# The mixing output one step behind its input, with the input's result in PSUM bank 0 behind the transposes

### Which function is being tuned?

```python
def _attn_ref(q, k, v):                      # q, k, v: 4 x 8 x 576 x 64
    ...
    out_d = sm_attn(q_d, k_d, v_d)           # softmax attention on means of 4 tokens (144 groups)
    out_up = np.repeat(out_d, factor, axis=2)
    mask = np.abs(pos[:, None] - pos[None, :]) < factor
    ...                                      # softmax attention of each token to its 7 neighbours
    return (out_up + out_local).astype(np.float32)

def _moe_ref(x, U, V, w_ch1, w_ch2):         # x: 4 x 576 x 512, U: 576 x 32, V: 32 x 576
    xt = x.transpose(0, 2, 1)
    h = xt @ U @ V                           # the mixing over tokens
    u = x + h.transpose(0, 2, 1)
    ch = np.maximum(u @ w_ch1, 0.0) @ w_ch2  # 512 -> 2048 -> 512
    return (u + ch).astype(np.float32)

def _moe2_ref(x, w_in, conv_w, w_out):       # 512 -> 1024, conv of 3 taps over tokens, gate, -> 512
    h = np.maximum(x @ w_in, 0.0)
    ...
    gate = 1.0 / (1.0 + np.exp(-conv_out))
    return (h * gate @ w_out).astype(np.float32)
```

### Which lines change?

In the 16 steps PE now runs the transposes of pair n-2, then mix_down of pair n-4, then both mix_ups of pair n-5. The mix_down result moves to bank 0, so mix_down waits until DVE has subtracted the maxima of this step's local scores, which stand in that bank. ACT copies the transposed probabilities ahead of the local exponentials, and rounds the mix_down result between the pooled exponentials. DVE takes the sums and reciprocals first, then add_mix of the first half of pair n-5, the residual of pair n-4, the pooling of the next pair's q and k (pool_qk, L848), and only then add_mix of the second half. The token transposes still wait for that second half. The tail rounds and what follows them are shifted by one pair in the same way.

```diff
--- before.py
+++ after.py
@@ -225,10 +225,10 @@
             return pl[:, n % RING, :].rearrange("p (i h k) -> p i h k", i=NI, h=2)
 
         def z_ps(n):
-            return ps[:, 7 if n < NP - 2 else 6, 384:512]
+            return ps[0:COPIES * RANK, 0 if n < NP - 4 else 7 if n < NP - 2 else 6, 384:512]
 
         def u_ps(n, s):
-            bank = {(NP - 2, 0): 7, (NP - 1, 0): 5, (NP - 1, 1): 7}.get((n, s), 4)
+            bank = {(NP - 3, 0): 7, (NP - 2, 0): 7, (NP - 1, 0): 5, (NP - 1, 1): 7}.get((n, s), 4)
             return ps[:, bank, 0:TN]
 
         def h_ps(m, n):
@@ -442,6 +442,8 @@
                 pe.wait_ge(qk_loaded[r], 16 * (n // RING + 1))
                 if n >= 1:
                     pe.wait_ge(lsub_ready, n)
+                if n >= 5:
+                    pe.wait_ge(zlo_ready, n - 4)
                 for h in range(2):
                     t.matmul(sl[:, h, :, :], idb[:], mask[:], start=True, stop=False, skip_group_check=True)
                 for i in range(NI):
@@ -525,7 +527,10 @@
                 pe.wait_ge(xq_ready, n + 1)
                 if n == 0:
                     pe.wait_ge(um_loaded, 16)
-                pe.wait_ge(pair_stored, min(n + 2, NP))
+                if n < NP - 4:
+                    pe.wait_ge(lsub_ready, n + 5)
+                else:
+                    pe.wait_ge(pair_stored, min(n + 2, NP))
                 if n == NP - 1:
                     pe.wait_ge(zlo_ready, n)
                 for blk in range(TB):
@@ -582,40 +587,46 @@
             def output_step(n):
 
                 if n >= 2:
+                    mix_down(n - 2)
+                if n >= 3:
                     pe.wait_ge(plt_ready, n + 1)
-                    mix_up(n - 2, 0)
+                    mix_up(n - 3, 0)
                 second_transposes(n)
+                if n >= NP - 2:
+                    pe.wait_ge(zlo_ready, n - 1)
                 local_output(n)
-                if n >= 2:
-                    pe.wait_ge(u_stored, 2 * (n - 2) + 1)
-                    mix_up(n - 2, 1)
+                if n >= 3:
+                    pe.wait_ge(u_stored, 2 * (n - 3) + 1)
+                    mix_up(n - 3, 1)
                 pooled_output(n)
 
             for n in range(NP):
                 local_scores(n)
                 pooled_scores(n)
-                if n >= 4:
-                    mix_down(n - 4)
                 if n >= 2:
                     transposes(n - 2)
-                if n >= 2:
                     output_step(n - 2)
-                if n >= 4:
-                    pe.wait_ge(u_stored, 2 * (n - 4) + 2)
+                if n >= 5:
+                    pe.wait_ge(u_stored, 2 * (n - 5) + 2)
                 if n >= 3:
                     tokens(n - 3)
 
 
             pe.wait_ge(lsub_ready, NP)
+            pe.wait_ge(zlo_ready, NP - 4)
             hidden(0, 0)
             for n in (NP - 2, NP - 1):
-                mix_down(n - 2)
                 transposes(n)
                 output_step(n)
-                pe.wait_ge(u_stored, 2 * (n - 2) + 2)
+                pe.wait_ge(u_stored, 2 * (n - 3) + 2)
                 tokens(n - 1)
                 hidden(0, n - NP + 3)
+            pe.wait_ge(pair_stored, NP)
+            mix_up(NP - 3, 0)
+            pe.wait_ge(xq_ready, NP - 1)
+            mix_up(NP - 3, 1)
             mix_down(NP - 2)
+            pe.wait_ge(u_stored, 2 * NP - 4)
             tokens(NP - 1)
             hidden(0, 3)
             mix_up(NP - 2, 0)
@@ -746,14 +757,14 @@
                 a.activation(h_hi[:, m % 4, 0:TILES[tile]], h_ps(m, TILES[tile]), ACT.Relu).then_inc(hhi_ready, 1)
 
             for n in range(NP):
+                if n >= 2:
+                    copy_transposed(n - 2)
+                local_exponentials(n)
+                pooled_exponentials(n, 0)
                 if n >= 4:
                     round_z(n - 4)
                 if n >= 2:
-                    copy_transposed(n - 2)
-                local_exponentials(n)
-                if n >= 2:
                     copy_second(n - 2)
-                pooled_exponentials(n, 0)
                 pooled_exponentials(n, 1)
                 if n >= 2:
                     copy_pooled_output(n - 2)
@@ -764,8 +775,8 @@
                     round_x(0, (n - NP + KC,))
             for n in (NP - 2, NP - 1):
                 relu(0, n - NP + 2)
+                copy_transposed(n)
                 round_z(n - 2)
-                copy_transposed(n)
                 copy_second(n)
                 copy_pooled_output(n)
                 copy_tokens(n - 1)
@@ -927,14 +938,15 @@
             for n in range(NP):
                 local_maxima(n)
                 pooled_maxima(n)
+                local_reciprocals(n)
+                if n >= 5:
+                    add_mix(n - 5, 0)
                 if n >= 4:
                     residual_z(n - 4)
-                    add_mix(n - 4, 0)
-                local_reciprocals(n)
-                if n >= 4:
-                    add_mix(n - 4, 1)
                 if n + 1 < NP:
                     pool_qk(n + 1)
+                if n >= 5:
+                    add_mix(n - 5, 1)
                 pooled_reciprocals(n)
                 if n >= 2:
                     store_pair(n - 2)
@@ -944,13 +956,15 @@
             for n in (NP - 2, NP - 1):
                 residual_h(0, n - NP + 2)
                 residual_z(n - 2)
-                add_mix(n - 2, 0)
-                add_mix(n - 2, 1)
+                add_mix(n - 3, 0)
+                add_mix(n - 3, 1)
                 store_pair(n)
             residual_h(0, 2)
+            add_mix(NP - 3, 0)
+            add_mix(NP - 3, 1)
             residual_z(NP - 2)
+            residual_h(0, 3)
             add_mix(NP - 2, 0)
-            residual_h(0, 3)
             residual_z(NP - 1)
             add_mix(NP - 2, 1)
             add_mix(NP - 1, 0)
```

### Where does the old version spend its time?

The page is one execution under the profiler, slowest core; times in us unless marked ns, Lnnn a source line. Parts: engine busy times, 40 slices in busy tenths (PEclk is TensorE's granted clock), DMA queues, the critical chain, the costliest instruction groups (busy, mean ns, idle before and its releaser), DMA issues.

```text
span 764.7 us, 12097 instructions
## 1 busy us (share of the span) xinstructions
PE 740.4 (97%) x4941; PEld 647.8 (85%) x4941; DVE 308.8 (40%) x554; ACT 232.5 (30%) x531; POOL 172.3 (23%) x222
## 2 busy tenths in 40 slices
PE   6889998999999999999999999999999999999998
PEld 3777776788888888888888888898888888888887
DVE  6678888321122111221122112211257483929281
ACT  3455556420121101210121102111145463727271
POOL 6766667579100000000000000433200000000000
PEclk8799999999999999999999999999999999999999
DMA  8444454234100000000000000111000101010101
GB/s 310 128 158 151 167 181 128 71 95 136 47 0 1 1 1 0 1 1 1 0 1 1 1 0 11 60 55 42 1 1 0 51 1 50 0 50 2 50 1 50
DMA packets 16230, 38.28 MB, mean 50 GB/s; under 512 B 1968, under 2 KB 4528, under 8 KB 16176
## 3 DMA queue, kind: packets, MB, share of 16 engines
q1 hardware_dynamic: 16176, 37.51, 15.3%
HBM read 32.78 MB, written 4.72 MB: 49 GB/s over the span
## 4 chain that ended last, share of the span: by engine, by line
PE 96%; DVE 2%; ACT 2%; issue 0%
PE ps L436 26%; PE ps L438 26%; PE ps L437 26%; PE ps L533 3%; PE ps L500 3%; PE ps L482 2%; PE ps L520 1%; PE ps L510 1%; PE ps L540 1%; PE ps L452 1%; ACT plt L710 1%; PE ps L465 1%; PE ps L472 1%; PE ps L577 1%; PE ps L446 1%
## 5 line engine op out<-in xcount | busy, mean ns | idle before, releaser
L916 DVE SCALAR_TENSOR_TENSOR h_lo<-ps,h_hi 128x462 fp32r<-128x462 f32 (+1 forms) x80 | 51.1, 639 | 317.6 <-ACT h_hi L746 317.6
L746 ACT ACTIVATE h_hi<-ps 128x462 fp32r<-128x462 f32 (+1 forms) x80 | 44.5, 556 | 342.5 <-PE ps L438 342.5
L436 PE MATMUL ps<-h_hi,wb 128*128 128x462 f32 (+1 forms) x320 | 119.2, 373 | 0.9 <-DVE xt L903 0.9
L436 PE MATMUL ps<-x_hi,wa_a 128*128 128x462 f32 (+1 forms) x320 | 119.5, 373 | 0.1
L437 PE MATMUL ps<-x_lo,wa_a 128*128 128x462 f32 (+1 forms) x320 | 119.3, 373 | 0.0
L438 PE MATMUL ps<-h_hi,wb 128*128 128x462 f32 (+1 forms) x320 | 119.3, 373 | 0.0
L438 PE MATMUL ps<-x_hi,wa_a 128*128 128x462 f32 (+1 forms) x320 | 119.2, 372 | 0.0
L437 PE MATMUL ps<-h_lo,wb 128*128 128x462 f32 (+1 forms) x320 | 118.5, 370 | 0.0
L386 POOL CAST wa_a<-stage 128x512 fp32r<-128x512 f32 x16 | 9.7, 608 | 297.6 <-PE ps L438 297.6
L436 PEld LDWEIGHTS ps<-h_hi,wb 128*128 128x128 f32 x320 | 60.3, 188 | 7.7 <-POOL wb L388 1.1
L436 PEld LDWEIGHTS ps<-x_hi,wa_a 128*128 128x128 f32 x320 | 60.4, 189 | 7.6 <-DVE x_lo L909 0.5
(11 more groups left out here) (95 smaller groups left out, 1076.4 us busy)
## 6 DMA issues: line engine op xcount, KB each, us to landing
stage<-w_slots SPq DMA_DIRECT2D x48, 256.0 KB, 2.7
qk<-qk_t SPq DMA_DIRECT2D x16, 586.0 KB, 5.7
vw<-v_win SPq DMA_DIRECT2D x16, 320.0 KB, 3.0
vg<-v_grp SPq DMA_DIRECT2D x16, 288.0 KB
out_t<-ostage SPq DMA_DIRECT2D x12, 231.0 KB, 2.0
out_t<-ostage SPq DMA_DIRECT2D x4, 230.5 KB, 2.2
out_t<-ostage SPq DMA_DIRECT2D x4, 230.0 KB, 2.0
um<-u_mix SPq DMA_DIRECT2D x1, 320.0 KB, 11.5
```

Of the source, the lines that this page charges most:

```text
L436: t.matmul(dst, w_lo, a_hi, start=start, stop=False)
L746: a.activation(h_hi[:, m % 4, 0:TILES[tile]], h_ps(m, TILES[tile]), ACT.Relu).then_inc(hhi_ready, 1)
L916: v.scalar_tensor_tensor(h_lo[:, m % 4, 0:w], h_ps(m, w), 0.0, h_hi[:, m % 4, 0:w].bitcast(F32), ALU.max, ALU.subtract).then_inc(hlo_ready, 1)
```

### How long did it take before?

| what | value |
|---|---|
| median of three runs (lowest to highest) | 770.31 us (769.96 to 770.53) |
| profiled execution: its time, its span | 766.45 us, 764.7 us |
| busy: PE, DVE, ACT, POOL | 740.4, 308.8, 232.5, 172.3 us |
| granted clock of TensorE, mean | 0.988 |
| one step in the middle, token transposes to token transposes (84.60 to 93.10 us) | 8.50 us |
| one step near the end of the 16 (110.10 to 118.91 us) | 8.81 us |
| a tail round, mix_down to mix_down (140.00 to 149.20 us) | 9.20 us |

### What was predicted before the run?

The prediction took the 16 steps and two tail rounds, where PE, ACT and DVE wait for one another, to decide the time. Terms summed to about +0.2 us, rounded to no change: 770.2 us, 8 in 10 between 767.0 and 772.6.

### Did it help?

Run time stayed within half a per cent, up by 0.46%.

The changed kernel takes 771.64 us (median of 20 runs, 766.54 to 778.14); the kernel before takes 766.59 us over 20 runs of its own. The ratio is estimated at 1.0046, 95% interval 1.003 to 1.0062: slower by about half a per cent, some 3.5 us.

A forecast was written before the change was run, and what follows sets the result against it.

The forecast's parts named there:

- PE's wait for ACT's copy: Middle step: PE's one real wait, 0.73 us for ACT's copy of the transposes; mix_down fills it, PE alone about 7.8 us.
- the two tail rounds: After the 16 steps: each loses the same 0.73 us wait, -1.4 us together.
- the middle step gives the gain back on DVE: Middle step: pooling now stands ahead of the second add_mix the token transposes wait for; 8.57 us, no shorter than 8.50.
- The loop from tokens to tokens: Middle step: chain from one set of token transposes to the next through PE, ACT and DVE, 8.57 us against 8.50 before.
- eight terms: Tokens/mask/scores 1.75, pooled scores/transposes 1.61, copies 0.83, exponential 0.77, sums/reciprocals 1.21, first add_mix/residual 0.61, pooling 1.26, second add_mix 0.53 us.
- the strongest other way: Earlier exponentials pull DVE ahead, second add_mix ends before PE asks; some 0.4 us less per step, 765.5 us; faster 0.33.
- each of the last steps loses 0.3 us behind x_lo: Last three of the 16 steps: x_lo (1.02 us) holds back the maxima and so mix_down; about +0.3 each, +1.0 us.
- The sum: Whole stage: full steps +0.6, last steps +1.0, step 4 -1.2, early steps +0.3, tail -1.4, pair 13 +0.9; about +0.2 us.
- step 4 without mix_up: Step 4 of the 16: it has no mix_up any more, -1.2 us.
- the mix_up of pair 13: Behind the two tail rounds: this mix_up comes on there, +0.9 us.
- the per-step term: Full middle steps: about eight at +0.07 us each, +0.6 us together.

### Why the prediction of no change was wrong

The main cause of the slowdown is the order of the work on DVE, for which PE now waits at two places of a step.

The first place is the token transposes. The change moved the second mixing addition behind the 1.35 us pooling of q and k, and the token transposes wait for that addition; so a middle step became longer, 8.81 us instead of 8.50, though PE's old wait of 0.73 us was gone. With that one order put back, the middle step took 8.23 us and the kernel 766.14 us instead of 771.64. This is more than a repair: at 8.23 us the step is shorter than before the change.

The second place is mix_down near the end of the 16 steps. It waits until DVE has subtracted the maxima, and there x_lo, a subtraction that DVE makes for the next product, stands ahead of them. PE waited 1.4 to 1.5 us, and after this wait the granted clock went from 1.00 to 0.50 (2.4 to 1.2 GHz), for up to 10 us. With x_lo made one step later, so that mix_down waits at most 0.82 us, the kernel took 767.18 us, and none of its 12 runs lost the clock; with the waits filled by matmuls of zeros it took 769.0 us. With both DVE orders mended the kernel took 765.19 us, ratio 0.9984 to before: nothing else in the change (the move to bank 0, the order on PE and ACT) is needed to explain the loss.

Two steps of the prediction failed. Its sum put a middle step at +0.07 us, and +0.31 was measured. And it had no term for the clock at all: the 14 of 20 runs with a lowered clock have a median of 772.1 us, the other 6 one of 768.6, 3.4 us apart. The measured 771.64 us does lie between the 767.0 and 772.6 that were given, but only by the luck of a high start: the range was set around three runs of before at 770.31 us, from 3.3 us below to 2.3 above, and against runs side by side the change costs about 3.5 us.

Point by point:

- That PE's wait for ACT's copy goes: right. It was 10.8 us in 13 times between 35 and 150 us, and none of it is left. In the two tail rounds the gain came too, 8.36 us from mix_down to mix_down instead of 9.20, 0.8 us where 0.73 was forecast.
- That the middle step gives the gain back on DVE: right in mechanism, too small in size. The loop from tokens to tokens was put at 8.57 us and measured 8.81. Five of its eight terms were right within 0.01 us, and the last (the second addition) was 0.02 too long. The other two are hand-overs on DVE: the first addition and the residual were put at 0.61 and took 0.75, the pooling was put at 1.26 and took 1.39. These start-to-start times came from pairs of rows that stood next to each other before (the pooling ahead of a reduction of sums: 1.26 us); in the new order the pooling is followed by the second addition. Why that hand-over is longer is not shown.
- That the strongest other way is a faster kernel, because the exponentials run earlier and pull DVE's work ahead: they did run earlier, but the addition was still held by the pooling in front of it. The stronger danger was on the slow side.
- That each of the last steps loses 0.3 us behind x_lo: about right for the wait itself (9.12 and 9.21 us where the zeros filled it and the clock held, 8.81 before). What it left out was the clock. A PE wait of 1.16 us, which the kernel before had in these steps without a fall in its profiled execution, became one of 1.4 to 1.5 us, and in the profiled execution of the changed kernel one step rose to 12.98 us by the fall behind it.
- The sum had no term for a later pooling. In one early step of the changed kernel's profiled execution the pooling waited 0.89 us for a load of q and k, and PE behind it 1.61 us; here too the clock went to 0.50 afterwards, for about 3 us.

Among the runs that kept the clock (a mean of 0.988 or more) the balance is 768.6 against 766.1 us, 2.5 us slower. The trace of the kernel with the matmuls of zeros shows where they are, up to the last token transposes (161.85 us against 159.78 before, +2.1): +0.4 ahead of step 4, step 4 without mix_up -1.05, step 5 with its wait for a load +0.52, steps 6 to 11 +0.31 each, steps 12 to 14 +0.3 to +0.4 each, step 15 +0.1, the two tail rounds -0.9 and -0.8, and +0.8 for the mix_up of pair 13 behind them. The signs and most sizes of the forecast hold; the per-step term was 0.07 where 0.31 was measured, and over eight middle steps that alone turns no change into 2 us.

The Trainium skill, "TensorE: Matmul & The Clock Gate", section "HAM oscillation — how this bites in real kernels", describes a matmul kernel that comes back at half clock after each of its waits for a load. By that account a wait of PE can cost more than its length, and the trace agrees: 0.50 behind the wait of 1.51 us, and mix_down 2.66 us instead of 1.54. The waits of that section's kernel are longer, about 3 to 5 us; that a wait of 1.4 to 1.6 us can be followed by a fall is what was measured here, and the measurement decides.

What stays open is which waits lower the clock. Waits of 1.37, 1.51, 1.59, 1.60 and 1.61 us were followed by 0.50, but one of 1.94 us, in the kernel with x_lo moved, was followed by 1.00. Over the runs, a lowered clock goes with mix_down's longest wait: it came in none of 12 runs with that wait at 0.82 us, in 14 of 20 with it at 1.51, and in 9 of 10 and 10 of 10 with it at 1.59 and 1.60 (the second addition put back, with and without x_lo moved). But it also came in 3 of 12 with the hole filled, and in 9 of 35 of the kernel before. That the falls go when this wait is made shorter is shown (none of 12 runs against 14 of 20), and filling the hole points the same way; why a given hole is followed by a fall and another is not stays open.

### What carries over to other kernels?

When work is moved into a hole of one engine, write down for every engine what now stands directly ahead of the instruction that the next step waits for; a short addition behind a long reduction on the same engine turned a saved 0.73 us into 0.31 us lost, and swapping the two lines was worth 0.58 us a step. Take start-to-start times for a new order only from pairs of rows of the same kind. And look at the longest wait of TensorE as well as at their sum: where a wait grew from 1.2 to 1.5 us, about 10 us at half clock followed in the profiled execution, and the runs with a lowered clock were 3.4 us longer at the median, more than the 2.5 us that the change lost with the clock held.

### What was not expected of the hardware?

- The granted clock stays at 0.50 for about 10 us after a single wait of 1.51 us, although PE is busy in every 2 us stretch from 120 to 130 us in the profiled execution of the changed kernel.
- x_lo, the same instruction on DVE, took between 0.64 and 1.56 us, and GpSimd (POOL) at work beside it accounts for the difference. In all six traces, each x_lo of the last steps that began while GpSimd ran an instruction ended 0.49 to 0.60 us behind the end of that instruction, and each that began beside none took 0.64 us. The longest, from the kernel with x_lo moved, stands below: GpSimd ended at 123.34 us, x_lo at 123.83. The 1.09 us of the changed kernel is the same: GpSimd's instruction of 0.61 us began 0.02 us ahead of x_lo, at 116.70, and x_lo ended 0.50 us behind its end. So the wait of mix_down also depends on where GpSimd stands when x_lo begins; whether this is what differs from run to run is not shown.

```profile
122.19 1.15 POOL L369 TENSOR_TENSOR pd<-pd,recd 72x576 f32<-72x576 f32 x1
...
122.27 1.56 DVE L920 TENSOR_TENSOR x_lo<-xt,x_hi 128x462 fp32r<-128x462 f32 x1
```
